# The folded weight product w3 x w_out as three rounded products instead of full float32 ones

## The diff under test

Every row block of w3 (transposed) and the whole of w_out are split into a high and a low part, and each of the 64 float32 matmuls of the late product becomes three float32r matmuls. Three row blocks (in halves) and w_out (in 8 rows) are split by GpSimd, one piece per pair of heads, within attention; block 3's low part is made by GpSimd behind attention, the high parts of blocks 3 to 7 by ScalarE and the low parts of 4 to 7 by VectorE. The loads of w3 and w_out are moved earlier. The logits of 15 pairs are summed ahead of the last pair's, and the normalising of the last pair's rows moves behind the one-hot table. ScalarE no longer waits for the first token tile (x_ld[0]) before it loads the second half of the first expert's weights. Regions of SBUF are rearranged.

```diff
@@ sync
-            with sp.Fori(0, PAIRS // 4 - 1) as it:
...
+            for p in range(2, EARLY + 1):
+                next_v(p, p % 2)
+                next_qk(p + 2, p % 2)
+                load_late(p - 1)
+            for n in range(WOUT_LOADS):
+                p = EARLY + 1 + n
+                next_v(p, p % 2)
+                next_qk(p + 2, p % 2)
                 load_wout(n)
...
+            sp.wait_ge(pv_done, PAIRS * PVS)
+            load_late(EARLY)
+            load_late(EARLY + 1)
+            sp.wait_ge(pair_bias_ready, PAIRS + 2)
+            load_late(FC - 1)
...
-            for g in range(LATE_BUFS, FC):
-                sp.wait_ge(late_psum, g - LATE_BUFS + 1)
+            for g in range(EARLY + 2, FC - 1):
+                sp.wait_ge(late_psum, g - EARLY - 1)
                 load_late(g)
-                store_late(g - LATE_BUFS)
+                store_late(g - EARLY - 2)
+            for g in range(FC - EARLY - 3, FC - 2):
+                store_late(g)
@@ gpsimd
+            def split_row_half(g, n):
+                part = slice(n * (F // 2), (n + 1) * (F // 2))
+                hi, lo, landed = [t[row_buf[g]][:, part] for t in (row_hi, row_lo, row_landed)]
+                if n == 0:
+                    pool.wait_ge(late_ld[g], 16)
+                pool.tensor_copy(hi, landed).then_inc(late_hi_done[g], 1)
+                pool.wait_ge(late_hi_done[g], n + 1)
+                pool.tensor_tensor(lo, landed, hi.bitcast(F32), ALU.subtract).then_inc(late_lo_done[g], 1)
+
+            def split_wout(n):
+                row, hi_row, lo_row = [t[:, ds(n, 1), :] for t in (wout_sb, wout_hi, wout_lo)]
+                pool.tensor_copy(hi_row, row).then_inc(wout_hi_done, 1)
+                pool.wait_ge(wout_hi_done, n + 1)
+                past_wait(pool)
+                pool.tensor_tensor(lo_row, row, hi_row.bitcast(F32), ALU.subtract).then_inc(wout_split, 1)
...
+            feed_pair(0, 0)
+            keep_rows(0, 0)
+            for p in range(1, 2 * EARLY + 1):
+                feed_pair(p // 2, p % 2)
+                split_row_half((p - 1) // 2, (p - 1) % 2)
+                keep_rows(p // 2, p % 2)
+            pool.wait_ge(wout_ld, WOUT_LOADS * 16)
+            with pool.Fori(0, FC // 2) as it:
+                for n in range(2):
+                    half, j = it + (EARLY + n), 1 - n
+                    feed_pair(half, j)
+                    split_wout(it * 2 + n)
+                    keep_rows(half, j)
+            feed_pair(PAIRS // 2 - 1, 1)
+            low_row(EARLY)
+            keep_rows(PAIRS // 2 - 1, 1)
@@ scalar
             evac_oT(PAIRS - 1)
+            high_row(EARLY)
+            high_row(EARLY + 1)
...
             late_rows_out(0)
+            high_row(FC - 1)
+            high_row(EARLY + 2)
+            late_rows_out(1)
+            high_row(EARLY + 3)
...
             late_rows_out(FC - 3)
-            late_rows_out(FC - 2)
-            act.wait_ge(x_ld[0], 16)
             for j in range(2):
                 act.wait_ge(lo_done, j + 1)
                 load_chunk(expert_chunk(expert_of(0), j + 2), j, stage_ld)
-            for j in range(2, 4):
-                split_chunk(0, 0, j)
+            late_rows_out(FC - 2)
+            split_chunk(0, 0, 2)
             late_rows_out(FC - 1)
+            split_chunk(0, 0, 3)
@@ vector
             modality_bias()
-            keep_logits(PAIRS - 1, 1)
-            normalise(PAIRS - 1, 1)
-
-
-            dve.wait_ge(lg_ready, PAIRS)
...
             link(dve.tensor_tensor(lg, lg, lg2, ALU.add))
+            keep_logits(PAIRS - 1, 1)
+            dve.wait_ge(lg_ready, PAIRS)
+            link(dve.tensor_tensor(lg4[:, :, B - 1], lg4[:, :, B - 1], lgp[:, PAIRS - 1], ALU.add))
...
+            normalise(PAIRS - 1, 1)
             x_rows = x_sb.rearrange("p i b w -> p (i b) w")
             dve.tensor_scalar(x_rows[:, :, DM + 1], top, -1.0, float(E), ALU.mult, ALU.add)
             dve.wait_ge(exp_ready, 1)
...
+            low_row(EARLY + 1)
...
+            low_row(EARLY + 2)
+            low_row(EARLY + 3)
...
+            low_row(FC - 1)
@@ tensor
                 for n in chunks:
-                    ins = pe.matmul(late_bank(g), late_w3T[g % LATE_BUFS][:, n, :], wout_sb[:, n, :], start=(n == 0), stop=(n == FC - 1))
+                    part = slice(n * P, (n + 1) * P)
+                    ins = three(late_bank(g), row_hi[j][:, part], row_lo[j][:, part], wout_hi[:, n, :], wout_lo[:, n, :],
+                                n == 0, n == FC - 1)
...
-            late_times_wout(0, range(2, 6))
+            late_times_wout(0, range(2, FC))
+            late_times_wout(1, range(0, 3))
             pe.wait_ge(onehot_ready, 1)
```

More of the change, by code:

```diff
@@ L46, in attention_moe_kernel @@
     BLOCKS = NT // BT
-    LATE_BUFS = 4
+    EARLY = 3
+    WOUT_LOADS = 4
     ROUNDS = STEPS + STEPS % 2
@@ L104, in attention_moe_kernel @@
     a = Region(R_EVEN)
+    a2 = Region(R_STAGE)
+    xo = [(a, a2)[j](f"xo{j}", [P, QT, 2 * D]) for j in range(2)]
     v_sb = [a(f"v_sb{j}", [P, QT, 2, D]) for j in range(2)]
-    a2 = Region(R_STAGE)
     qT = [a2(f"qT{j}", [P, QT * P]) for j in range(2)]
@@ L113, in attention_moe_kernel @@
     oT = a2("oT", [P, QT * P])
-    xo = [(a, a2)[j](f"xo{j}", [P, QT, 2 * D]) for j in range(2)]
     ident_wg = a2("ident_wg", [P, HP, OW])
+    assert a.at >= R_EVEN + 4 * CH * 4
     lg_heads = a("lg_heads", [P, QT, 2, E])
@@ L121, in attention_moe_kernel @@
     pair_bias = [a(f"pair_bias{j}", [P, 2, 2 * P]) for j in range(2)]
-    assert a.at <= R_ODD and a2.at <= R_STEP, (a.at - R_ODD, a2.at - R_STEP)
+    assert a.at <= R_EVEN + 5 * CH * 4 and a2.at <= R_STEP, (a.at - R_EVEN, a2.at - R_STEP)
     o = Region(R_ODD)
     wout_sb = o("wout_sb", [P, FC, DM])
-    late_w3T = [o(f"late_w3T{j}", [P, FC, P]) for j in range(LATE_BUFS)]
+    wout_lo = Region(R_ODD)("wout_lo", [P, FC, DM], F32R)
+    wout_hi = o("wout_hi", [P, FC, DM], F32R)
     late_out = [o(f"late_out{j}", [P, DM]) for j in range(2)]
+    row_bufs = [R_EVEN + n * CH * 4 for n in (6, 7, 5, 2, 3)] + [o.at]
     neg_s = [o(f"neg_s{j}", [P, 2 * P]) for j in range(5)]
     bias = o("bias", [P, H * 2 * P])
+    assert o.at >= row_bufs[-1] + 2 * F * 4
     rel = o("rel", [P, 2 * P])
@@ L139, in attention_moe_kernel @@
     assert o.at <= R_STAGE
+    row_hi, row_lo, row_landed = [], [], []
+    for j, at in enumerate(row_bufs):
+        row_hi.append(Region(at)(f"row_hi{j}", [P, F], F32R))
+        row_lo.append(Region(at + F * 4)(f"row_lo{j}", [P, F], F32R))
+        row_landed.append(Region(at + F * 4)(f"row_landed{j}", [P, F]))
+    row_buf = (0, 1, 2, 3, 4, 0, 1, 5)
     wall = Region(R_EVEN)("wall", [P, 4 * 2 * WE], F32R)
@@ L227, in attention_moe_kernel @@
         late_psum, late_ready = map(sem, ("late_psum", "late_ready"))
-        late_ld = [sem(f"late_ld{j}") for j in range(LATE_BUFS)]
+        late_ld = [sem(f"late_ld{g}") for g in range(FC)]
+        late_hi_done = [sem(f"late_hi_done{g}") for g in range(FC)]
+        late_lo_done = [sem(f"late_lo_done{g}") for g in range(FC)]
+        wout_hi_done, wout_split = map(sem, ("wout_hi_done", "wout_split"))
         late_st = [sem(f"late_st{j}") for j in range(2)]
@@ L273, in two_banks, with head_rows @@
             return banks[n].rearrange("p (g c) -> p g c", g=2)
+        def head_rows(lo, hi):
+            return two_banks(3)[:, :, 0:QT * OW].rearrange("p h (i w) -> p h i w", w=OW)[:, :, :, lo:hi]
         def probT_landed(p, i):
@@ L302, in load_wout, with load_late @@
             def load_wout(n):
-                sp.dma_start(wout_sb[:, ds(n, 1), :], wout_rows[:, ds(n, 1), :]).then_inc(wout_ld, 16)
+                part = slice(n * FC // WOUT_LOADS, (n + 1) * FC // WOUT_LOADS)
+                sp.dma_start(wout_sb[:, part, :], wout_rows[:, part, :]).then_inc(wout_ld, 16)
+            def load_late(g):
+                sp.dma_start(row_landed[row_buf[g]], m_w3[g]).then_inc(late_ld[g], 16)
             load_qk(0, 0)
@@ L317, in _ @@
                 sp.dma_start(mid[0:rows, i, :, :], ids[i * P:i * P + rows, :, :]).then_inc(mid_ld, 16)
-            def load_late(g):
-                sp.dma_start(late_w3T[g % LATE_BUFS].rearrange("p c m -> p (c m)"), m_w3[g]).then_inc(late_ld[g % LATE_BUFS], 16)
+            load_late(0)
             def next_qk(p, j):
@@ L334, in _ @@
             next_qk(3, 1)
-            with sp.Fori(0, PAIRS // 4 - 1) as it:
[L336 to L346, removed]
-                load_wout(n)
-            for g in range(2, LATE_BUFS):
-                load_late(g)
+            for p in range(2, EARLY + 1):
[6 more added lines that the diff above has]
+                next_qk(p + 2, p % 2)
+                load_wout(n)
+            with sp.Fori((EARLY + 1 + WOUT_LOADS) // 2, PAIRS // 2 - 1) as it:
+                for j in range(2):
+                    next_v(it * 2 + j, j)
+                    next_qk(it * 2 + (j + 2), j)
+            for j in range(2):
+                next_v(PAIRS - 2 + j, j)
```

(46 more changed lines are left out.)

## The program it belongs to

```python
# attention, a mixture of 8 experts (one expert per token, 2304 tokens), then:
x = attention(q, k, v)                      # 4 batches x 8 heads, 576 x 64, window of 128
logits = x @ w_gate + modality_bias[modality_id]
e_idx = np.argmax(logits, axis=1)
for e in range(E):                          # E = 8
    h = np.maximum(x[mask] @ w1[e], 0.0)    # 512 x 1024
    out[mask] = gate_w[mask, None] * (h @ w2[e])
# the second layer, on the result x of the first:
a = x @ w1
b = x @ w2
h = a * b @ w3                              # w3 is 1024 x 1024
return h @ w_out                            # w_out is 1024 x 512
```

## Baseline

| | us |
|---|---|
| median of 3 runs | 763.5 (762.71 to 766.71) |
| the profiled execution | 764.11, span 762.2 |
| TensorE matmul busy in the span | 725.8 (95%) |
| VectorE, ScalarE, GpSimd busy | 313.5, 185.2, 176.3 |
| L1160, share of the chain that ended last, on two banks of it | 6% |

### Its profile

The page is one execution under the profiler, slowest core; times in us unless marked ns, Lnnn a source line. Parts: engine busy times, 40 slices in busy tenths (PEclk is TensorE's granted clock), DMA queues, the critical chain, the costliest instruction groups (busy, mean ns, idle before and its releaser), DMA issues.

```text
span 762.2 us, 14147 instructions
## 1 busy us (share of the span) xinstructions
PE 725.8 (95%) x4472; PEld 596.1 (78%) x4473; DVE 313.5 (41%) x828; ACT 185.2 (24%) x507; POOL 176.3 (23%) x192
## 2 busy tenths in 40 slices
PE   5999999899999999999999969999999999999995
PEld 3666666544578888888888769899899898998994
DVE  4888889762264544444444511211211211112111
ACT  4777777302222000000013031212121111121210
POOL 6111112176026000000026142222122122222221
PEclk9999999999999999999999989999999999999998
DMA  5334437088554210010005221010100200100001
GB/s 140 106 118 150 150 117 247 28 282 277 176 177 154 69 28 20 22 28 14 28 14 192 85 72 42 14 70 1 70 15 1 83 0 14 69 0 28 15 1 41
DMA packets 28804, 60.12 MB, mean 79 GB/s; under 512 B 7904, under 2 KB 7904, under 8 KB 28768
## 3 DMA queue, kind: packets, MB, share of 16 engines
q1 hardware_dynamic: 20512, 35.48, 14.8%
q10 hardware_dynamic: 5344, 14.68, 5.7%
q0 software_dynamic: 2912, 9.48, 3.2%
HBM read 44.12 MB, written 11.57 MB: 73 GB/s over the span
## 4 chain that ended last, share of the span: by engine, by line
PE 89%; DVE 5%; issue 3%; ACT 1%; POOL 1%; DVEq 0%; POOLq 0%; ACTq 0%
PE bank2and L1160 6%; PE bank4and L1049 5%; PE bank4and L1051 5%; PE bank4and L1050 5%; PE bank0and L1310 4%; PE bank0and L1311 4%; PE bank0and L1312 4%; PE bank2and L1310 4%; PE bank2and L1311 4%; PE bank2and L1312 4%; PE bank0and L1049 4%; PE bank6and L1049 4%; PE bank6and L1051 4%; PE bank0and L1051 4%; PE bank6and L1050 4%; PE bank0and L1050 4%
## 5 line engine op out<-in xcount | busy, mean ns | idle before, releaser
L1026 DVE TENSOR_TENSOR ab_sb<-a_sb,bank2and 128x384 f32<-128x384 f32 x48 | 26.6, 554 | 175.5 <-PE bank2and L1312 175.5
L473 POOL TENSOR_TENSOR wall<-stage,wall 128x2048 fp32r<-128x2048 f32 (+1 forms) x10 | 46.0, 4602 | 219.3 <-ACT wall L646 155.0
L552 ACT ACTIVATE prob<-neg_s,neg_max 128x256 f32<-128x256 f32 (+2 forms) x160 | 74.9, 469 | 32.7 <-DVE neg_max L763 32.5
L496 POOL TENSOR_TENSOR abT_lo<-ab_sb,abT_hi 128x384 fp32r<-128x384 f32 x48 | 48.8, 1017 | 144.0 <-ACT abT_hi L671 144.0
L1310 PE MATMUL bank0and<-yT_hi,wall 128*128 128x384 f32 x192 | 65.1, 339 | 1.5 <-DVE yT_lo L1017 1.5
L667 ACT ACTIVATE a_sb<-bank0and 128x384 f32<-128x384 f32 x48 | 23.6, 492 | 175.5 <-PE bank0and L1312 175.5
L1311 PE MATMUL bank0and<-yT_lo,wall 128*128 128x384 f32 x192 | 64.9, 338 | 0.0
L1312 PE MATMUL bank0and<-yT_hi,wall 128*128 128x384 f32 x192 | 64.8, 337 | 0.0
L1312 PE MATMUL bank2and<-yT_hi,wall 128*128 128x384 f32 x192 | 64.1, 334 | 0.0
L1310 PE MATMUL bank2and<-yT_hi,wall 128*128 128x384 f32 x192 | 64.1, 334 | 0.0
L1311 PE MATMUL bank2and<-yT_lo,wall 128*128 128x384 f32 x192 | 64.1, 334 | 0.0
(11 more groups left out here) (204 smaller groups left out, 1368.9 us busy)
## 6 DMA issues: line engine op xcount, KB each, us to landing
stage<-in_moe_w ACTq DMA_DIRECT2D x12, 1024.0 KB, 5.3
x_cur<-x_sorted SPq DMA_DIRECT2D x28, 256.0 KB, 2.7
qT<-in_q SPq DMA_DIRECT2D x16, 320.0 KB, 3.0
kT<-in_k SPq DMA_DIRECT2D x16, 320.0 KB, 3.4
v_sb<-in_v SPq DMA_DIRECT2D x16, 320.0 KB, 4.2
late_w3T<-in_moe_w SPq DMA_DIRECT2D x8, 512.0 KB, 6.9
y_cur<-y_sb SPq DMA_DIRECT2D x5, 768.0 KB, 3.6
wout_sb<-in_moe_w_out SPq DMA_DIRECT2D x8, 256.0 KB, 4.2
```

What stands on the lines that cost most here:

```text
L473: return pool.tensor_tensor(wall[:, ds(lo_at, CH)], stage[j % 2], wall[:, ds(hi_at, CH)].bitcast(F32), ALU.subtract)
L496: pool.tensor_tensor(abT_lo[:, f, :], ab_sb[f % 2], abT_hi[:, f, :].bitcast(F32), ALU.subtract).then_inc(ab_lo_done, 1)
L552: act.activation(prob[u][0:rows, 0:nk], neg_s[u % 5][0:rows, 0:nk], ACT.Exp, scale=-1.0, bias=neg_max[0:rows, u:u + 1], accum_out=rowsum[j ...
```

## Measured

Change in run time: -0.49%.

| | before | after |
|---|---|---|
| median of 15 runs, us | 764.35 (762.71 to 767.16) | 760.6 (758.63 to 762.22) |
| ratio, 95% interval | | 0.9951 (0.9941 to 0.9962) |
| the profiled execution, us | 764.11, span 762.2 | 759.0, span 757.1 |
| TensorE matmul busy in the span, us | 725.8 | 715.5 |
| GpSimd busy in the span, us | 176.3 | 208.0 |

What follows compares the result with a forecast made beforehand. TensorE was taken as the bound behind attention until the first expert step, with routing next; 763.5 - 9.7 (first expert product) + 0.8 (attention) gave about 754.6 us; predicted 754.5, range 750.5 to 760.5.

Steps and rivals of the forecast that it cites:

- one term that was called small: At the first tile's load: expert weights loaded without the wait for the tile can slow it a little; no size given.
- Three rounded products cost TensorE 11 us less than one of float32: Late product behind attention: 64 matmuls, each about 0.175 us cheaper as three rounded products, take 11.2 us off TensorE.
- Work behind the first expert product only shifts: Expert steps: TensorE-bound, so they simply shift with the 9 to 10 us gained at the first expert product.
- The splits fit into GpSimd's idle time within attention: Attention: about 1.9 us of splitting fits GpSimd's 6.8 us idle per pair; slight VectorE delays cost 0.5 to 1 us.
- The strongest rival: GpSimd's splits slow VectorE 7 us over 14 pairs, scatters start 4 us later: about 765 us; no chance of its own.
- The first tile would be there at 188 to 189: Routing before the first expert step: tile arrives at about 188 to 189, transposes could start at about 186.5.
- The scatters would run as before: Routing: the 20 scatters were taken from the old profile, 153.2 to 184.4; the sum had no term for slower issues.
- Summing the logits of 15 pairs ahead would bring the one-hot table 2 us forward: Routing behind attention: logits of 15 pairs summed early bring the one-hot table some 2 us forward.
- ScalarE's high parts might give it back: Behind attention: two high parts, waiting for late loads, precede the exponential VectorE needs; may cost the some 2 us.
- about 10 us of slack: Routing: between the scattered tile's landing, some 3 us after its request at 185.3, and its transposes' start at 198.2.

## Looking back

### Why the prediction was right in direction and wrong in size

The forecast was 754.5 us, 9 us under the kernel before, with 760.5 as the upper end; the change measured 760.6, 3.75 us under it. The cut in TensorE's work was as forecast. The main cause of the shortfall is one term that was called small: the change lets ScalarE load 2 MB of expert weights without waiting for the first sorted tile of tokens, and they crowd the DMA engines while the tile's rows are still being scattered. With that wait back the kernel took 756.76 us, some 4 us less. The steps one by one:

**Three rounded products cost TensorE 11 us less than one of float32: right.** The forecast took 0.858 us for a float32 matmul of 512 columns and 0.68 to 0.69 us for three rounded ones. The trace after has three so, start to start 0.69 us here and 0.68 in most of the stretch (timeline of the kernel after):

```profile
150.67 0.39 PE L1131 MATMUL bank2and<-wout_hi,row_hi 128*128 128x512 f32 x1
...
151.36 0.39 PE L1131 MATMUL bank2and<-wout_hi,row_hi 128*128 128x512 f32 x1
```

TensorE was through with its part of the product ahead of the tile's transposes at 186.4, where 186.5 had been forecast.

**Work behind the first expert product only shifts: right.** From its start to the end of the span it is 561.7 us before and 561.5 after.

**The splits fit into GpSimd's idle time within attention: right.** A piece takes 0.615 and 1.275 us, 1.89 together, and the copies beside them keep their times (717 ns against 720). The first matmul of the late product came at 140.7 and 140.4 in two traces without the splits, and between 140.3 and 142.9 in six with them, 1.0 us later in the mean; 0.5 to 1 had been forecast, but with this spread it is no firm number. The strongest rival, 7 us lost to the splits and scatters 4 us later, did not come: the first scatter was issued at 153.4 instead of 153.2.

**The first tile would be there at 188 to 189, and loading the expert's weights without the wait for the tile would slow its load "a little": this is the term that was mis-sized, and the main cause.** The tile was asked for at 189.2 and landed at 192.1. With the wait for the tile put back in front of the 2 MB of weights (and the copy of one late result back in its old place ahead of it, where it ran at 182.9 either way), the kernel took 756.76 us, a ratio of 0.9895 (0.9877 to 0.9914) to the kernel before, where the change had 0.9951 (0.9941 to 0.9962): 0.56%, some 4 us, of the expected gain came back. The trace divides it in two. The last scatters landed 5.4 us behind the start of their last issue instead of 2.9, with the DMA engines full between 184 and 188 us (share 1.04; with the wait 0.16), and so the tile was asked for 2.7 us later, counted from the first scatter. Its own load was not slower (2.85 us against 2.93): what the 2 MB delayed was the landing that the load waits for, and not the load, as the forecast had it. And TensorE idled for 5.7 us instead of 3.0, whereupon its granted clock fell from 1.00 to 0.50 (from 2.4 to 1.2 GHz), and the first expert product began 3.5 us behind the tile's landing instead of 2.4. Filling the wait with 24 matmuls whose results nobody uses brought the same 1.1 us back in the trace (its time, 759.65, is not apart from the change's). That these transfers slow each other although different engines ask for them fits what the Trainium skill says ("DMA: Bandwidth & Descriptors", section "Issuing engines are not separate DMA queues": the transfers run on the same 16 engines and interleave, whichever engine started them). The trace agrees: a 256 KB load of rows of w_out, which waited for no scatter, took 9.3 us when ScalarE's requests came 1 us before and 2 us behind its own, against 2.85 us for the tile's load later; the last scatters and a store were under way then too, and the shares are not told apart.

**The scatters would run as before: wrong, and not in the sum at all.** VectorE's subtractions for the low parts of w3 run while GpSimd issues the 20 scatters, and hold it up: three issues beside them take 1.85, 1.57 and 1.86 us instead of 1.15, 1.15 and 0.97. Four such subtractions of 1024 columns added to the old kernel, with no DMA traffic added, stretched the same three issues to 1.85, 1.58 and 1.86 us. Leaving these low parts out of the changed kernel alone, with the high part multiplied in their place, made it 758.33 us (ratio 0.9932, 0.9912 to 0.9952) and moved the tile's request by 1.3 us; left out together with the wait for the tile put back, 755.35 us (0.9871, 0.9849 to 0.9893), which is within a microsecond of the 754.5 forecast. So this is the second and smaller cause, 1 to 2 us. In time its share is not apart from noise; in the issues it is plain. A third part is read from the traces and was not tried alone: the change also has the first expert's two subtractions of 2048 columns earlier, at 171.6 and 179.5 instead of 176.6 and 182.0, so that they stretch two issues (2.36 and 2.50 us) where they stretched one (2.03). The issues took 26.5 us from first to last in the kernel before, 30.3 in the change, and still 28.7 and 28.0 in the two kernels without the low parts. The Trainium skill ("SBUF — State Buffer", section "Who interferes with whom") says that a VectorE instruction with two SBUF inputs contends with a GpSimd instruction that reads SBUF. The trace agrees, and it shows more than the page's remark that tensor_tensor was not seen to stall DMAs issued by GpSimd: these indirect ones it does stall.

**Summing the logits of 15 pairs ahead would bring the one-hot table 2 us forward, and ScalarE's high parts might give it back: right in the net, for another reason.** ScalarE's exponential was in time (146.1, against 148.0 before). What ate the gain is GpSimd's own low part: a VectorE multiplication on 160 columns stood beside it for 2.55 us instead of 0.32. The one-hot copy began at 148.5 instead of 149.1, the first scatter at 153.4 instead of 153.2.

**A smaller item, not foreseen:** TensorE waited 1.3 us at 165.7 for a late result's bank, since ScalarE stood at the request for the first expert's weights until VectorE's tables were there. In the two kernels without VectorE's low parts it was 0.2 and 0.3 us. It costs nothing as long as TensorE waits for the tile later; it would count once the tile came in time. This was read in the traces, and not tried alone.

### What to carry to other kernels

When a stage that hid a chain of transfers is shortened, the slack of that chain is to be read not only from its present times but also against everything the same edit moves into it: here the tile had about 10 us of slack and 11 us were cut from the product that hid it; a dropped wait in front of 2 MB then delayed it by 2.7 us and subtractions on VectorE by 1 to 2, and the idle time left cost another 1.1 in clock. A wait that seems needless (weights waiting for an unrelated tile) may be what keeps the DMA engines free for the transfer on the critical path; before it is dropped, look at the DMA share in the stretch where the loads would now fall.

### What the runs showed of the hardware that was not expected

- A VectorE subtraction with both inputs in SBUF holds up GpSimd's issue of an indirect transfer: beside one the issue took 1.57 to 2.50 us instead of 0.97 to 1.15, also in the old kernel with no DMA traffic added. All five in the changed kernel ended 0.8 to 1.0 us behind the end of the subtraction beside which they began. The other way round, a VectorE multiplication that takes 0.32 us alone took 2.55 beside a GpSimd subtraction of 2.40.
- The landing of the scatters does not follow the last issue one for one: with issues ending 2.2 us later in the old kernel, the rest landed 3.0 instead of 4.7 us behind it.
- After 5.7 us of idle TensorE the granted clock was at 0.50 (1.2 GHz) when it took up work again, and after 5.2 us it was there within the first 0.3 us of work; after 1.7, 2.7 and 3.0 us it stayed at 1.00, all in the same place of the program.
